# The first layer's last 1536 tokens by the rank-15 scheme, with all attention beside its first 1536

**Profiler page.** How to read it: one execution, slowest core, us unless ns; L and a number is a source line. 1 busy time by engine, 2 the same in 40 slices (tenths; PEclk the granted TensorE clock), 3 DMA queues, 4 the chain that set the end, 5 groups by cost and what they waited for, 6 DMA issues and landing times. The chain is left out here.

```text
span 1050.3 us, 17792 instructions
## 1 busy us (share of the span) xinstructions
PE 1028.9 (98%) x6018; PEld 963.5 (92%) x6018; DVE 642.2 (61%) x1266; ACT 473.0 (45%) x1148; POOL 480.8 (46%) x583
## 2 busy tenths in 40 slices
PE   8989999999999999999999998999999999999997
PEld 8888999999888888888888887999999999999997
DVE  4678455665455454555444546768766866686674
ACT  3444333433433343333333425557555755575551
POOL 5446264676466356545221921725362634262221
PEclk9999999999999999999999999999999999999998
DMA  6444122324223132222123268655665575556521
GB/s 155 114 114 114 31 76 76 109 78 124 84 82 106 38 106 89 86 62 90 53 69 121 90 228 289 206 164 158 212 199 156 154 252 152 162 157 195 165 75 48
DMA packets 129888, 132.29 MB, mean 126 GB/s; under 512 B 80129, under 2 KB 100098, under 8 KB 129282
## 3 DMA queue, kind: packets, MB, share of 16 engines
q1 hardware_dynamic: 129794, 131.10, 41.9%
HBM read 101.19 MB, written 29.88 MB: 125 GB/s over the span
## 5 line engine op out<-in xcount | busy, mean ns | idle before, releaser
L687 POOL TENSOR_TENSOR xh<-stage,xh 128x384 fp32r<-128x384 f32 x93 | 95.9, 1053 | 209.6 <-ACT xh L895 208.2
L1463 PE MATMUL acc<-xh,arena 128*128 128x512 f32 (+2 forms) x756 | 169.2, 368 | 0.6 <-DVE xh L1125 0.5
L1422 PE MATMUL ps_g<-xh,arena 128*128 128x512 f32 (+2 forms) x756 | 168.8, 367 | 0.1
L1422 PE MATMUL ps_v<-xh,arena 128*128 128x512 f32 (+2 forms) x756 | 168.7, 367 | 0.0
L1463 PEld LDWEIGHTS acc<-xh,arena 128*128 128x128 f32 x756 | 128.7, 189 | 16.6 <-DVE xh L1125 1.4
L1422 PEld LDWEIGHTS ps_g<-xh,arena 128*128 128x128 f32 x756 | 129.0, 189 | 15.6 <-DVE xh L1104 0.3
L1422 PEld LDWEIGHTS ps_v<-xh,arena 128*128 128x128 f32 x756 | 128.9, 189 | 15.2
L804 ACT COPY dec<-ps_t 64x128 f32<-64x128 f32 x182 | 47.3, 260 | 166.2 <-PE ps_t L1375 165.0
L835 ACT CAST xh<-hid 128x512 fp32r<-128x512 f32 (+2 forms) x84 | 47.0, 559 | 131.5 <-DVE hid L1120 130.5
L1510 PE MATMUL acc<-arena,xh 128*128 128x384 f32 x288 | 96.9, 336 | 2.1 <-DVE xh L1179 2.1
L1511 PE MATMUL acc<-arena,xh 128*128 128x384 f32 x288 | 96.9, 337 | 0.0
(11 more groups left out here) (217 smaller groups left out, 2443.3 us busy)
## 6 DMA issues: line engine op xcount, KB each, us to landing
arena<-w_parts SPq DMA_DIRECT2D x160, 384.0 KB, 3.5
w_parts<-xh SPq DMA_DIRECT2D x24, 512.0 KB, 2.7
raw<-in_r SPq DMA_DIRECT2D x24, 192.0 KB, 2.8
raw<-in_k SPq DMA_DIRECT2D x24, 192.0 KB, 3.5
raw<-in_v SPq DMA_DIRECT2D x24, 192.0 KB, 3.6
w_down<-xh SPq DMA_DIRECT2D x12, 384.0 KB, 2.6
dec<-y SPq DMA_DIRECT2D x4, 1152.0 KB, 7.4
arena<-w_down SPq DMA_DIRECT2D x4, 1152.0 KB, 6.7
```

What stands on the lines that cost most here:

```text
L687: pool.tensor_tensor(h_part(p, u, 1), sig[:, u, :], h_part(p, u, 0).bitcast(f32), ALU.subtract).then_inc(hlo2_done, 1)
L1422: last = pe.matmul(out_ap, lhs, rhs, start=(done == 0), stop=(done == total - 1))
L1463: last = pe.matmul(acc[m][:, 0:tokens(n)], x, z, start=(f == 0 and e == 0), stop=(f == NF - 1 and e == 2))
```

**Timings so far.**

| | before |
|---|---|
| median of 3 runs | 1048.8 us (1047.71 to 1052.58) |
| the profiled execution's own time | 1052.07 us |
| span of the profile | 1050.3 us |
| PE (matmul) busy | 1028.9 us (98%), 6018 matmuls |
| PEld (weight load) busy | 963.5 us (92%) |
| DVE (VectorE) busy | 642.2 us (61%) |
| ACT (ScalarE) busy | 473.0 us (45%) |
| POOL (GpSimd) busy | 480.8 us (46%) |
| DMA | 132.29 MB, mean 126 GB/s |

**Computes.**

```python
for t in range(S):
    kt, vt, rt = (k[:, :, t], v[:, :, t], r[:, :, t])
    cur = np.einsum('bhd,bhe->bhde', u[None] * kt, vt)
    y[:, :, t] = np.einsum('bhd,bhde->bhe', rt, state + cur)
    state = w[None, :, :, None] * state + np.einsum('bhd,bhe->bhde', kt, vt)

def _moe_ref(x, w_gate, w_val, w_out, rms_g):
    rms = np.sqrt(np.mean(x * x, axis=-1, keepdims=True) + 1e-06)
    xn = x / rms * rms_g
    g = xn @ w_gate
    silu = g * (1.0 / (1.0 + np.exp(-g)))
    return silu * (xn @ w_val) @ w_out

def _moe2_ref(x, w_gate, w_val, w_out):
    gate = 1.0 / (1.0 + np.exp(-(x @ w_gate)))
    return gate * (x @ w_val) @ w_out
```

**Change tried.**

- The first layer is direct for its first 1536 tokens only, in four blocks of 384. Its last 1536 tokens are two super-blocks of the rank-15 stream, ahead of the second layer's four. In these, VectorE multiplies gate by its sigmoid as well (silu_out), down products are made transposed, ScalarE brings them out of PSUM, and GpSimd adds them up.
- All attention runs beside the first three of the four blocks: 14 units ahead, the other 82 over 312 of the 432 places of the direct stage. A slice has nine places, one before each three matmuls, where it had three, one before each nine. Scores follow the turn by two places and outputs by four, where before these were one and two. Units and turned inputs take two PSUM banks in turn.
- Tokens from 768 on are stored to DRAM after attention (x1) and read back, for the last two direct blocks and for the stream.
- The rank-15 sums of weights are now made for both layers, 16 runs of 5 parts. VectorE makes them, in 17 two-term steps of 128x128 a run, 272 in all, with 4 copies a run by ScalarE. GpSimd's sums are gone; it still makes the low parts.

The core of the diff:

```diff
-BLOCKS = (256, 384, 384, 512, 512, 512, 512)
+BLOCKS = (384, 384, 384, 384)
 FIRST = tuple(sum(BLOCKS[:j]) for j in range(len(BLOCKS) + 1))
 NB1 = len(BLOCKS)
-TB = 512
+TB = 384
 N1 = NF * NB1
+STEP = 9
 J2 = 384
 SB2 = 2 * J2
-NSB = B * S // SB2
+NL1 = (B * S - FIRST[NB1]) // SB2
+NST = NL1 + B * S // SB2
 CB2 = SB2 // P
+DIRECT = 2 * TB // P
 RANK = 15
 TRIPLES = NF // 3
-PAIRS2 = NSB * TRIPLES
+PAIRS2 = NST * TRIPLES
 RUNS = 2 * PAIRS2
 PART = 3
 NPARTS = RANK // PART
 WSLOTS = 9
 SLICE = 18 * P
-NPREP = 4 * 2 * TRIPLES
-WEIGHTS_OF = ((0, 0, 1, 0, 0, 0, 0, 0, 0),
-              (0, 1, -1, 0, -1, 0, 0, -1, 0),
-              (0, 0, 0, 0, 1, 0, 0, 0, 0),
-              (1, 0, 0, 0, 0, 0, 0, 0, 0),
-              (0, 0, 0, 0, 1, 0, 0, 1, 0),
-              (0, 0, -1, 0, 1, 0, 0, 0, 0),
-              (1, 0, 0, 0, 1, 0, 0, 1, 0),
-              (0, 0, 0, 0, 1, 0, 0, 0, 1),
-              (1, 1, 0, 0, -1, 0, 0, 0, 0),
-              (0, 0, 0, 0, 1, 0, 1, 1, 0),
-              (0, 0, -1, -1, 0, 1, 0, 0, 0),
-              (0, 0, 0, 1, 0, -1, 0, 0, -1),
-              (-1, 0, 0, 1, 0, -1, 1, 0, -1),
-              (0, 0, 0, 1, 0, 0, 0, 0, 0),
-              (0, 0, 0, 0, 0, 1, 0, 0, 1))
+LAYER_RUNS = 2 * TRIPLES
+NPREP = 2 * LAYER_RUNS * NPARTS
+PREP_FIRST = 40
+UNIT_SPAN = STEP * NF * (NB1 - 1) - 12
+PART_ORDER = (1, 0, 2, 4, 3)
+SINGLES = (((0, 0),), ((0, 2), (2, 4)), (), ((1, 3),), ())
+STEPS = (((1, 4, 7, '+'), (2, 4, 2, '-')),
+         ((1, 1, 2, '-'), (1, ('here', 1), ('last', 1), '-')),
+         ((0, 0, ('last2', 1), '+'), (1, 4, 8, '+'), (2, 0, 1, '+'), (2, ('here', 2), 4, '-')),
+         ((2, 5, 8, '+'), (0, 3, ('here', 2), '-'), (0, ('here', 0), 0, '-'), (0, ('here', 0), 6, '+')),
+         ((2, 3, ('last', 2), '-'), (1, 5, 2, '-'), (1, ('here', 1), 3, '-'), (0, 4, 6, '+'), (0, ('here', 0), 7, '+')))
 BLOCK_OF = {1: 2, 8: 3, 10: 5, 12: 0}
 SUMS = (0, 3, 5, 2, 6, 4, 7, 9, 11, 13, 14)
 OUT_ORDER = (1, 0, 3, 2, 4, 5)
-LEAD = 10
+LEAD = 14
...
-        for j in range(NB1 - 1):
-            first = LEAD if j == 0 else FIRST[j + 1] // P * PAIRS
-            last = FIRST[j + 2] // P * PAIRS
-            for n, a in enumerate(range(first, last)):
-                begins[3 * NF * j + n * 32 // (last - first)] = a
+        begins = {n * UNIT_SPAN // (UNITS - LEAD): LEAD + n for n in range(UNITS - LEAD)}
         def turns_at(at):
             return begins.get(at)
         def scores_at(at):
-            return begins.get(at - 1)
+            return begins.get(at - 2)
         def outputs_at(at):
-            return begins.get(at - 2)
-        def chunk_after(a):
+            return begins.get(at - 4)
+        def chunk_ended_at(at):
+            a = outputs_at(at)
             return a // PAIRS if a is not None and a % PAIRS == PAIRS - 1 else None
-        def chunk_ended_at(at):
-            return chunk_after(outputs_at(at))
         def input_at(at):
-            return chunk_ended_at(at - 3)
-        def chunk_begun_at(at):
-            a = outputs_at(at)
-            return a // PAIRS if a is not None and a % PAIRS == 1 else None
-        def slice_at(at):
-            return (at + 4) // 3 if at % 3 == 2 and 3 <= (at + 4) // 3 < NF else None
+            return chunk_ended_at(at - 5)
+        def split_at(at):
+            n, q = divmod(at, STEP)
+            m = {2: 4 + 2 * n, 6: 5 + 2 * n}.get(q)
+            return m if m is not None and m < NF else None
+        part_begins = {PREP_FIRST + 20 * (i // NPARTS) + 3 * (i % NPARTS): i for i in range(NPREP)}
+        part_begins.update({PREP_FIRST + 4 * NPREP + 5 * f: NPREP + f for f in range(NF)})
+        def steps_before(i):
+            return sum(len(STEPS[e % NPARTS]) for e in range(i))
+        def part_at(at):
+            return part_begins.get(at)
+        def back_at(at):
+            j, place = divmod(at, STEP * NF)
+            m = {60: 0, 70: 1, 80: 2}.get(place)
+            return (j + 1, m) if m is not None and DIRECT * P <= FIRST[j + 1] < FIRST[NB1] else None
...
+        users = [("unit", a) for a in range(LEAD)]
+        for at in range(STEP * N1):
+            if input_at(at) is not None:
+                users.append(("input", input_at(at)))
+            if turns_at(at) is not None:
+                users.append(("unit", turns_at(at)))
+        def turn_bank(user):
+            return (ps_t, ps_x)[users.index(user) % 2]
         def unit_bank(a):
-            return ps_g if a < LEAD and a % 2 else ps_t
+            return turn_bank(("unit", a))
+        def input_bank(c):
+            return (ps_y, ps_y, acc[2])[c] if c < 3 else turn_bank(("input", c))
+        def input_read(c):
+            return (xlo_done, c + 1) if c < DIRECT else (xhi_done, c + 1)
...
             return ps_y[:, DM:DM + 2 * D]
         def output_bank(c):
-            return acc[1 + c] if c < 2 else ps_y
+            return (acc[1], acc[2], acc[1])[c] if c < 3 else ps_y
...
+        def layer_of(b):
+            return 0 if b < NL1 else 1
+        def weights_of(T):
+            return LAYER_RUNS * layer_of(super_of(T)) + T % LAYER_RUNS
+        def rows_total(q, c):
+            if layer_of(q // TRIPLES) == 0:
+                return 3 * CB2 * (q // TRIPLES) + CB2 * (q % TRIPLES - 1) + c + 1
+            return 3 * CB2 * NL1 + CB2 * (q - TRIPLES * NL1) + c + 1
+        def layer_of_pair(q):
+            return layer_of(q // TRIPLES) if q >= 0 else None
         def ends_super(p):
             return p % TRIPLES == TRIPLES - 1 and p < PAIRS2 - 1
         def super_of(T):
-            return T // (2 * TRIPLES)
+            return T // LAYER_RUNS
...
+            def store_x(c):
+                sp.wait_ge(xhi_done, c + 1)
+                t0 = P * (c - DIRECT)
+                sp.dma_start(x1[:, :, t0:t0 + P], x_out[:, c % 2, :, :]).then_inc(x_stored[c % 2], 16)
+                x_sent[c % 2] += 16
+            def x_all_stored():
+                for slot in range(2):
+                    sp.wait_ge(x_stored[slot], x_sent[slot])
+            def load_back(j, m):
+                i = KC * (j - 2) + m
+                if i >= 2:
+                    sp.wait_ge(xb_lo, i - 1)
+                x_all_stored()
+                t0 = FIRST[j] - DIRECT * P
+                sp.dma_start(x_back[:, i % 2, :].bitcast(f32), x1[:, m, t0:t0 + TB]).then_inc(x_back_in[i % 2], 16)
...
+            def add_rows(q, c):
+                if layer_of_pair(q) != 0 or q % TRIPLES == 0:
+                    return
+                pool.wait_ge(evicted, CB2 * q + c + 1)
+                if q % TRIPLES >= 2:
+                    pool.wait_ge(rows_added, rows_total(q - 1, c))
+                pool.tensor_tensor(o_acc[:, c, :], o_acc[:, c, :], o_tmp[:, c % 2, :], ALU.add).then_inc(rows_added, 1)
...
             def input_hi_attention(c):
-                j = block_of(c)
-                t0 = P * c - FIRST[j]
                 act.wait_ge(xs_turned, c + 1)
-                if t0 == 0 and j >= 2:
-                    act.wait_ge(value_done, NF * (j - 1))
-                act.copy(x_hi[:, j % 2, :, t0:t0 + P],
-                         ps_x[:, 0:DM].rearrange("p (m t) -> p m t", m=KC)).then_inc(xhi_done, 1)
+                if c < DIRECT:
+                    j = block_of(c)
+                    t0 = P * c - FIRST[j]
+                    place = x_hi[:, j % 2, :, t0:t0 + P]
+                else:
+                    if c >= DIRECT + 2:
+                        act.wait_ge(x_stored[c % 2], 16 * ((c - DIRECT) // 2))
+                    place = x_out[:, c % 2, :, :]
+                act.copy(place, input_bank(c)[:, 0:DM].rearrange("p (m t) -> p m t", m=KC)).then_inc(xhi_done, 1)
+            def input_back_hi(j, m):
+                i = KC * (j - 2) + m
+                act.wait_ge(x_back_in[i % 2], 16 * (i // 2 + 1))
+                act.wait_ge(value_done, NF * (j - 1))
+                act.copy(x_hi[:, j % 2, m, :], x_back[:, i % 2, :].bitcast(f32)).then_inc(xb_hi, 1)
...
+            def part_singles(i):
+                m, part = divmod(i, NPARTS)
+                if i >= 2:
+                    act.wait_ge(prep_lo, i - 1)
+                elif SINGLES[part]:
+                    act.wait_ge(*wlo_of(10))
+                act.wait_ge(prep_in, 16 * (m + 1))
+                for n, q in SINGLES[part]:
+                    act.copy(part_sum[i % 2][:, n * P:(n + 1) * P],
+                             part_in[:, q % KC, q // KC * P:(q // KC + 1) * P]).then_inc(prep_single, 1)
+            singles_before = [sum(len(x) for x in SINGLES[:part + 1]) for part in range(NPARTS)]
...
+            def evict(q, c):
+                if layer_of_pair(q) != 0:
+                    return
+                act.wait_ge(rows_done, CB2 * q + c + 1)
+                if q % TRIPLES == 0:
+                    if q >= TRIPLES:
+                        act.wait_ge(y1_rows[q // TRIPLES - 1], 16 * CB2)
+                    place = o_acc[:, c, :]
+                else:
+                    before = rows_total(q, c) - 1
```

(178 more changed lines are left out.)

474 lines of the change are left out of this document (236 added, 238 removed).

**Outcome.** Run time went up by 11.2%.

The kernel after takes 1166.55 us (median of 4, 1164.77 to 1170.65), the one before 1048.7 us: ratio 1.1122, 95% interval 1.108 to 1.1163. It is 118 us slower.

The account below looks back on a forecast made before the run. TensorE was taken to bound the kernel. From 1048.8 us: 15 less matmul work, 3 less weight waiting, plus 4 lead, 6 waits and 2 SiLU products gave 1042.8; 4 off for banks and places gave 1039 us, range 1022 to 1060.

Parts of the forecast that it names:

- TensorE's own work: Whole kernel: direct layer and stream matmuls fall from 840 to 825 us, taking 15 us off; attention stays at 1.8 us a unit.
- VectorE's load: Beside the 82 attention units: gating, attention, weights and about 230 sums need 276 to 299 us of TensorE's 310.
- The step that failed: Beside attention: VectorE at 276 to 299 of 310 us in fixed order adds only 6 us of waits.
- the strongest way to the slower side: Sums at 0.53 us each: VectorE needs 317 us, TensorE stands some 25 us, 1062 us in all; slower overall given 0.23.
- Finer places and two banks: In attention's order on TensorE: two PSUM banks and finer places should free the turns, taking 4 us off.
- The longer lead and the stream: Longer lead at the start adds 4 us; the stream's SiLU products on VectorE add 2 us.

**Why the prediction was wrong.**

The prediction was 1039 us in a range of 1022 to 1060, with faster by over 0.5% as the likeliest outcome (0.58). The time is 1166.55 us, 118 us slower than before.

**The main cause.** The preparation of the stream's weights stands in the in-order queues of VectorE, ScalarE and GpSimd, among the masks, copies and gating products that TensorE waits for. It is now for two layers: 16 runs of sums lie in the same 382 us of the span that held 8 before (first to last sum 105.7 to 487.3 us, before 105.9 to 489.3 us), and attention is denser there too. TensorE's matmuls stood for 80 of the 480 us from 60 to 540 us, where before they stood for none of the 490 us from 110 to 600, and the granted clock of the stretch was 0.93 to 0.94 in place of 1.00. With the preparation taken off the compute engines, and with all attention, places, distances and written bytes kept, the kernel took 1066.45 us, 1.0143 of the one before where the full change is at 1.1122: 100 of the 118 us. No run kept the preparation for one layer, or kept both and thinned out attention, so how much lies in the doubling and how much in the denser attention beside it stays open. Dense attention by itself is not it, as that run shows, and neither is it needed: some 27 us were lost in the last block, behind all attention (94 us against 66.5 from the last mask to the stream).

**What of the preparation costs it.** Leaving out VectorE's 272 sums alone gave 31 us (1135.04). Replacing each by a one-input instruction of the same 128x128 gave 22 us (1144.48), as the mean went from 454 to 282 ns: most of the sums' price is that a VectorE instruction with both inputs in SBUF stands until the running GpSimd instruction ends (up to 1105 ns where 277 are the least; four in a row each ended some 0.15 us after one of GpSimd's). The Trainium skill states the contention in "SBUF — State Buffer", section "Who interferes with whom": a VectorE instruction with two SBUF inputs contends with a GpSimd instruction that reads SBUF, and a reduction does not. This case's trace agrees, 272 reductions at 269 to 289 ns beside the same GpSimd work. One load of weight columns in place of 16 gave 15 us (1151.96): VectorE and ScalarE had stood up to 6 us for one, with a gating product behind it. These are single runs, where four runs of the full change lie 6 us apart. The rest, splits in high and low parts, ScalarE's waits for stores to land (36 us of them once sums and loads were out) and for rows of the down weights (20 us in the last block), was only measured together with these, in the 100 us, and is not told apart here.

**Point by point.** (A place is a point before each three matmuls of a layer at which work of attention or of the preparation is put in.)

- *TensorE's own work.* The forecast took 0.1736 us a matmul, 4752 of them, and 1.8 us a unit of attention, 310 us for the 82 units and the layer's matmuls between them. This held where TensorE could run: without the preparation the masks of these units lie between 55.6 and 368.7 us, 313 us. With it they lie between 59.7 and 446.1 us, 386 us.
- *VectorE's load.* It was put at 276 to 299 us in that stretch with 0.35 to 0.45 us for a sum. The trace has 301 us, and 0.454 us in the mean. The size was nearly right. The sum had a slip in it: at the forecast's own 1.6 us a unit, 82 units are 131 us and not 123, and with 62 in place of 64 us for the gating it comes to 282 to 305 us, still less than 310.
- *The step that failed* is the one from load to time: 276 to 299 of 310 us was read as "fits, add 6 us of waits". In its place stand 84 us of waits of TensorE's weight loads beside attention and the lower clock. A queue in fixed order that was forecast to be 89 to 96% full had little room to make up for lateness: from the scores of a unit to its outputs there is 1.04 us (two places of three matmuls), and in one wait of TensorE in the trace (3.57 us, ended at 166.5 us) four sums took 4.19 us, with 1.3 us of other steps between them and the mask. It is not the burst alone: with the sums spread over three places the kernel took 1162.64 us, 4 us less, though this run also moved the splits. All that stands in the queue between request and mask counts, not the sum of busy time.
- *What was left out:* ScalarE and GpSimd were not looked at, nor the DMAs that the new order makes their queues and VectorE's stand for. With the sums back on GpSimd the kernel took 1207.72 us, since then ScalarE, which waits for them, came late with its copies (82 us of TensorE's waits). So the strongest way to the slower side, sums at 0.53 us each and 1062 us, named an engine and not the mechanism, and was 105 us short.
- *Finer places and two banks* were given 4 us. With scores and outputs three and six places behind the turn, in place of two and four, the kernel took 1174.7 us, and without the preparation 1078.69 against 1066.45: the short distance is the better one, and not a cause of the loss. Whether finer places and two banks gave the 4 us no run shows.
- *The longer lead and the stream* were given 4 us and 2 us; the lead was not measured by itself. The stream lost 14 us (628.7 us against 414.9 for 1152 matmuls less, which are 200): its first 20 us hold 79 matmuls at a clock of 0.83, and its stretch of the first layer 554 in 100 us against 577 in the second. Without the preparation it took as long, 630 us, so this part has another cause, which no run isolated. The trace shows TensorE's matmuls standing 10 us from 540 to 760 us, 5 of them for low parts of the stream's inputs on GpSimd and 4 for ScalarE's copies of products.

Taken together, in spans of the profiled executions: the direct stage ended 120 us later than its matmuls ask for. 105 us of this go with the preparation (540.1 to 435.2 us): 73 beside attention, 27 in the last block, 4 before. 15 stay, which no run tells apart. With the 14 us of the stream, and less the 15 us by which TensorE's work did shrink, these make 119 of the measured 118 us.

**What to carry to other kernels.**

When work is moved to lie beside a stage, follow each result that the bottleneck awaits through the in-order queue of its engine: add up what can stand there between request and result, waits for DMAs and other engines included, and hold it against the time between request and use. A busy sum that fits says little. Work in the background that comes late can cost far more than the 15 us that fewer matmuls brought here. To find whether background work is the cause, take all of it off at once before taking its parts apart: parts out alone gave 31 and 15 us, all of it 100.

**What the runs showed of the hardware.**

A 128x128 float32 step of VectorE with two inputs in SBUF takes 277 ns at the least and 454 ns in the mean beside GpSimd, up to 1105 ns; a reduction of the same tile takes 269 to 289 ns. The product with the sigmoid, which has one input in PSUM, keeps 544 to 560 ns in all 48 of the kernel after. With TensorE standing some 18 of 100 us (200 to 400 us of the kernel after), its granted clock is 0.93; without the preparation, where it stands 1 and 2 of 100 us, the clock is 1.00 and 0.98.
